# Split expert operands of the first token pass, kept in device memory for the second and third pass

## What was changed

In the first pass the split operands of each unit, high and low parts side by side, are also written to device memory (`kept1`: 14 blocks of 128x128 fp32 in two parts, 1.835 MB a unit; `kept2`: 1.049 MB a unit). In the second and third pass SyncE loads them straight into the high and low tiles. TensorE then waits for these loads, and GpSimd and ScalarE do not split or sum weights there. The load of raw weights in the first pass waits until the tile has been written out. The first load of the second pass stands in SyncE's program behind the writes of the last unit.

```diff
+    kept1 = nc.dram_tensor("kept1", [UNITS, P, 2 * OPS * 2 * P], fp32, kind="Internal").ap()
+    kept2 = nc.dram_tensor("kept2", [UNITS, P, 2 * 2 * DM], fp32, kind="Internal").ap()
...
             def first_weights(V, e, s):
                     wait_alone(sp, p_done, V * OPS - OPS)
+                    wait_alone(sp, e_out[r], e * (16 * UE // 2) + 16 * (s // 2))
...
+            def keep_first(V, e, s):
+                wait_alone(sp, e_split, V + 1)
+                sp.dma_start(rows_of(kept1, e, s), f(ehl[s % 2][:, :, :, :, :]).rearrange("p l a c f -> p (l a c f)")
+                             ).then_inc(e_out[s % 2], 16)
+
+            def keep_second(V, e, s):
+                wait_alone(sp, f_split, V + 1)
+                sp.dma_start(rows_of(kept2, e, s), f(fhl[s % 2][:, :, :, :]).rearrange("p l c d -> p (l c d)")
+                             ).then_inc(f_out[s % 2], 16)
+
+            def first_again(p, e, s):
+                V = unit_number(p, e, s)
+                wait_alone(sp, p_done, V * OPS - OPS)
+                if isinstance(V, int) and V < UNITS + 2:
+                    sp.wait_ge(e_out[s % 2], 16 * UNITS // 2)
+                sp.dma_start(f(ehl[s % 2][:, :, :, :, :]).rearrange("p l a c f -> p (l a c f)"), rows_of(kept1, e, s)
+                             ).then_inc(e_back[s % 2], 16)
+
+            def second_again(p, e, s):
+                V = unit_number(p, e, s)
+                wait_alone(sp, z_done, V * TH - TH)
+                if isinstance(V, int) and V < UNITS + 2:
+                    sp.wait_ge(f_out[s % 2], 16 * UNITS // 2)
+                sp.dma_start(f(fhl[s % 2][:, :, :, :]).rearrange("p l c d -> p (l c d)"), rows_of(kept2, e, s)
+                             ).then_inc(f_back[s % 2], 16)
...
+            with sp.Fori(1, E) as e:
                 for s in range(UE):
-                    V = unit_number(p, 0, s)
-                    first_weights(V, 0, s)
...
+                    V = unit_number(0, e, s)
+                    first_weights(V, e, s)
+                    keep_first(V - 1, *before_of(e, s, 1))
+                    second_weights(V - 1, *before_of(e, s, 1))
+                    keep_second(V - 2, *before_of(e, s, 2))
+            keep_first(UNITS - 1, E - 1, UE - 1)
+            second_weights(UNITS - 1, E - 1, UE - 1)
+            keep_second(UNITS - 2, E - 1, UE - 2)
+            keep_second(UNITS - 1, E - 1, UE - 1)
+            for p in range(1, PASSES):
+                for s in range(UE):
+                    first_again(p, 0, s)
+                    if s:
+                        second_again(p, 0, s - 1)
+                    elif p > 1:
+                        second_again(p - 1, E - 1, UE - 1)
+                    if s == 2:
                         outputs(p - 1, 0, 3)
                         outputs(p - 1, 3, 3)
                 with sp.Fori(1, E) as e:
                     for s in range(UE):
-                        V = unit_number(p, e, s)
-                        first_weights(V, e, s)
-                        second_weights(V - 1, e if s else e - 1, (s - 1) % UE)
-            second_weights(PASSES * UNITS - 1, E - 1, UE - 1)
+                        first_again(p, e, s)
+                        second_again(p, *before_of(e, s, 1))
+            second_again(PASSES - 1, E - 1, UE - 1)
...
             def hidden(V, s, p, opens, back=None):
-                pe.wait_ge(e_split, V + 1)
+                if back is None:
+                    pe.wait_ge(e_split, V + 1)
+                else:
+                    wait_alone(pe, e_back[r], back * 16 + 16)
```

More of the change, by code:

```diff
@@ L151, in attention_moe_moe_kernel @@
         xw = sb("xw", [P, OPS, 2, NH], fp32, AT + XS)
-        eh, el, ew, fh, fl, fw, a21 = [], [], [], [], [], [], []
+        ehl, eh, el, ew, fhl, fh, fl, fw, a21 = [], [], [], [], [], [], [], [], []
         at = W0
         for r in range(2):
[L155 to L158, removed]
+            ehl.append(sb(f"ehl{r}", [P, 2, OPS, 2, P], fp32r, at))
+            eh.append(ehl[r][:, 0, :, :, :])
+            el.append(ehl[r][:, 1, :, :, :])
+            ew.append(sb(f"ew{r}", [P, OPS, 2, P], fp32, at + OPS * 2 * P * 4))
+            a21.append(sb(f"a21_{r}", [P, 2, P], fp32, placed[f"ehl{r}"]))
             at = placed[f"a21_{r}"]
@@ L162, in attention_moe_moe_kernel @@
         for r in range(2):
[L163 to L166, removed]
+            fhl.append(sb(f"fhl{r}", [P, 2, 2, DM], fp32r, at))
+            fh.append(fhl[r][:, 0, :, :])
+            fl.append(fhl[r][:, 1, :, :])
+            fw.append(sb(f"fw{r}", [P, 2, DM], fp32, at + 2 * DM * 4))
+            at = placed[f"fhl{r}"]
         xt = sb("xt", [P, 4, 2, NH], fp32, at)
@@ L242, in attention_moe_moe_kernel @@
         f_in = [sem(f"f_in{r}") for r in range(2)]
+        e_out = [sem(f"e_out{r}") for r in range(2)]
+        f_out = [sem(f"f_out{r}") for r in range(2)]
+        e_back = [sem(f"e_back{r}") for r in range(2)]
+        f_back = [sem(f"f_back{r}") for r in range(2)]
         e_chain = sem("e_chain")
@@ L436, in unit_number, with fetched @@
             return e * UE + (p * UNITS + s)
+        def fetched(p, e, s):
+            return e * (UE // 2) + ((p - 1) * UNITS + s) // 2
         @block.sync
@@ L537, in second_weights, with rows_of @@
                     wait_alone(sp, z_done, V * TH - TH)
+                    wait_alone(sp, f_out[r], e * (16 * UE // 2) + 16 * (s // 2))
                 sp.dma_start(fw[r][:, :, :],
                              w2f[bass.ds(e * F2 + f0, UX), :].rearrange("(c p) d -> p c d", p=P)).then_inc(f_in[r], 16)
+            def rows_of(kept, e, s):
+                return kept[bass.ds(e * UE + s, 1), :, :].rearrange("o p n -> p (o n)")
+            def keep_first(V, e, s):
[20 more added lines that the diff above has]
+                             ).then_inc(f_back[s % 2], 16)
             def outputs(p, t, n):
@@ L546, in outputs, with before_of @@
                              z_sb[:, p % 2, t:t + n, :]).then_inc(out_sem, 16)
-            for p in range(PASSES):
-                for s in range(UE):
-                    V = unit_number(p, 0, s)
-                    first_weights(V, 0, s)
-                    if V:
-                        second_weights(V - 1, 0 if s else E - 1, (s - 1) % UE)
-                    if p and s == 2:
+            def before_of(e, s, n):
+                return (e, s - n) if s >= n else (e - 1, s - n + UE)
+            for s in range(UE):
+                first_weights(s, 0, s)
+                if s:
+                    keep_first(s - 1, 0, s - 1)
+                    second_weights(s - 1, 0, s - 1)
+                if s > 1:
+                    keep_second(s - 2, 0, s - 2)
+            with sp.Fori(1, E) as e:
+                for s in range(UE):
+                    V = unit_number(0, e, s)
[8 more added lines that the diff above has]
+            for p in range(1, PASSES):
+                for s in range(UE):
+                    first_again(p, 0, s)
+                    if s:
+                        second_again(p, 0, s - 1)
+                    elif p > 1:
+                        second_again(p - 1, E - 1, UE - 1)
+                    if s == 2:
                         outputs(p - 1, 0, 3)
@@ L711, in weights @@
                 if not ends:
-                    sums(V + 1, (s + 1) % UE, e * (UE // 2) + (p * UNITS + s + 1) // 2)
+                    sums(V + 1, (s + 1) % UE, e * (UE // 2) + (s + 1) // 2)
             sums(0, 0, 0)
-            for p in range(PASSES):
+            for s in range(UE):
+                weights(0, 0, s)
+            with pool.Fori(1, E - 1) as e:
                 for s in range(UE):
[L717 to L730, removed]
+                    weights(0, e, s)
+            for s in range(UE):
+                if s == 0:
+                    pool.wait_ge(y_free, LAST_Y + 2)
+                    pool.wait_ge(xs_lo, len(XPARTS))
+                if s < 2:
+                    mixture(1, 2 * s, xt)
+                    mixture(1, 2 * s + 1, xt)
+                weights(0, E - 1, s, s == UE - 1)
+            second_lo(UNITS - 1, UE - 1)
+            for p in range(2, PASSES):
+                pool.wait_ge(xs_lo, p * len(XPARTS))
+                for i in range(4):
+                    mixture(p, i, xt)
         @block.tensor
@@ L885, in product, with hidden @@
                 done.then_inc(p_done, 1)
-            def hidden(V, s, p, opens):
+            def hidden(V, s, p, opens, back=None):
                 r = s % 2
                 start = isinstance(V, int) and V == 0
-                pe.wait_ge(e_split, V + 1)
+                if back is None:
+                    pe.wait_ge(e_split, V + 1)
+                else:
+                    wait_alone(pe, e_back[r], back * 16 + 16)
                 if not start:
@@ L922, in hidden, with tokens @@
                 product(at5, r, S4, B22, False)
-            def tokens(V, s):
+            def tokens(V, s, back=None):
                 r = s % 2
```

(19 more changed lines are left out.)

## The program it belongs to

```python
N, D, E, F = (2304, 512, 8, 1024)
for e in range(E):
    h = np.maximum(x @ w1[e], 0.0)
    ye = h @ w2[e]
    out += P[:, e:e + 1] * ye
```

## The kernel as it stood

| | |
|---|---|
| time, median of 3 | 2030.39 us (2029.41 to 2031.12) |
| span of the profiled execution | 2027.2 us |
| TensorE busy | 2017.9 us (100%) |
| VectorE, ScalarE, GpSimd busy | 1291.4, 792.9, 1307.4 us |
| chain that ended last | PE 97%; L936 (tokens) 38%, L882 (hidden) 34% |
| GpSimd: el L692, fl L702 | 472.4 and 274.8 us |
| granted TensorE clock | 1.000 |
| busy share of the 16 DMA engines, 1050 to 1400 us | 0.23, at 68 GB/s |
| most that a 3 us slice moved, 960 to 1080 us | 363 GB/s, while the output of the first pass was written |
| TensorE waits listed from 760 us on | none |
| GpSimd in 2000 to 2007 us | idle, while TensorE ran 42 matmuls |

### One profiled run, no edit

How to read it: one execution, slowest core, us unless ns; L and a number is a source line. 1 busy time by engine, 2 the same in 40 slices (tenths; PEclk the granted TensorE clock), 3 DMA queues, 4 the chain that set the end, 5 groups by cost and what they waited for, 6 DMA issues and landing times.

```text
span 2027.2 us, 35864 instructions
## 1 busy us (share of the span) xinstructions
PE 2017.9 (100%) x11800; PEld 1855.5 (92%) x11800; DVE 1291.4 (64%) x2700; ACT 792.9 (39%) x1571; POOL 1307.4 (64%) x1883
## 2 busy tenths in 40 slices
PE   9999999999999999999999999999999999999999
PEld 6999999999989899999999999999899999999998
DVE  8877768756585655655675556555666655565555
ACT  7665656544333323333342333233333333332331
POOL 5545555565567666667777666767867676667673
PEclk9999999999999999999999999999999999999999
DMA  5544535223122222222232222222223222222221
GB/s 153 134 109 121 128 99 131 77 76 91 46 69 63 73 62 72 63 72 63 73 100 67 68 67 72 62 72 62 72 63 104 64 72 63 72 71 64 72 63 63
DMA packets 178081, 161.45 MB, mean 80 GB/s; under 512 B 28992, under 2 KB 127808, under 8 KB 177984
## 3 DMA queue, kind: packets, MB, share of 16 engines
q1 hardware_dynamic: 177696, 159.93, 28.2%
q10 hardware_dynamic: 288, 0.30, 0.1%
HBM read 155.47 MB, written 4.72 MB: 79 GB/s over the span
## 4 chain that ended last, share of the span: by engine, by line
PE 97%; DVE 2%; ACT 1%; issue 0%; DVEq 0%; ACTq 0%
PE bank L936 38%; PE bank L882 34%; PE bank L815 10%; PE bank L822 10%; PE bank L806 1%; PE bank L768 1%; PE bank L780 1%; PE bank L764 0%; PE bank L738 0%; PE bank L788 0%; DVE prob L1278 0%; ACT prob L1017 0%; PE bank L956 0%; DVE gl L1403 0%; DVE z_sb L1442 0%
## 5 line engine op out<-in xcount | busy, mean ns | idle before, releaser
L692 POOL TENSOR_TENSOR el<-ew,eh 128x256 fp32r<-128x256 f32 x672 | 472.4, 738 | 295.0 <-ACT eh L1001 295.0
L1451 DVE SCALAR_TENSOR_TENSOR z_sb<-bank,gate,z_sb 128x512 f32<-128x512 f32 x540 | 404.1, 749 | 251.7 <-PE bank L936 251.7
L882 PE MATMUL bank<-xh,eh 128*128 128x384 f32 x1344 | 450.4, 335 | 0.0
L882 PE MATMUL bank<-xh,el 128*128 128x384 f32 x1344 | 450.2, 335 | 0.0
L936 PE MATMUL bank<-fh,gl 128*128 128x512 f32 x1152 | 450.1, 391 | 0.0
L936 PE MATMUL bank<-fl,gh 128*128 128x512 f32 x1152 | 449.9, 391 | 0.0
L882 PE MATMUL bank<-xl,eh 128*128 128x384 f32 x1344 | 449.6, 335 | 0.0
L936 PE MATMUL bank<-fh,gh 128*128 128x512 f32 x1152 | 449.0, 390 | 0.4 <-DVE z_sb L1442 0.4
L702 POOL TENSOR_TENSOR fl<-fw,fh 128x256 fp32r<-128x256 f32 x384 | 274.8, 747 | 137.3 <-ACT fh L1001 136.9
L1001 ACT ACTIVATE p<-bank 128x384 f32<-128x384 f32 x96 | 47.2, 492 | 668.9 <-PE bank L882 668.9
L607 POOL TENSOR_TENSOR wl<-stage,wh 128x256 fp32r<-128x256 f32 x256 | 200.7, 804 | 137.0 <-ACT wh L1001 135.9
(11 more groups left out here) (126 smaller groups left out, 2931.8 us busy)
## 6 DMA issues: line engine op xcount, KB each, us to landing
fw<-in_moe_w_dram SPq DMA_DIRECT2D x96, 512.0 KB, 3.7
ew<-in_moe_w_dram SPq DMA_DIRECT2D x96, 256.0 KB, 2.8
stage<-in_moe_w_in_dram SPq DMA_DIRECT2D x64, 256.0 KB, 2.9
stage<-in_moe_w_out_dram SPq DMA_DIRECT2D x64, 256.0 KB, 2.6
a<-in_moe_w_dram SPq DMA_DIRECT2D x96, 128.0 KB, 2.7
ew<-in_moe_w_dram SPq DMA_DIRECT2D x96, 128.0 KB, 2.9
acc<-in_k_dram SPq DMA_DIRECT2D x24, 288.0 KB, 4.5
acc<-in_q_dram SPq DMA_DIRECT2D x24, 288.0 KB, 4.7
```

Source lines behind the costliest of these rows:

```text
L692: last = pool.tensor_tensor(el[r][:, a, :, :], ew[r][:, a, :, :], f(eh[r][:, a, :, :]), ALU.subtract)
L882: done = pe.matmul(ps, w[r][:, a, kc, :], x[:, b, kc, :], start=(first and kc == 0 and w is eh and x is xh), stop=(kc == 1 and w is el), s ...
L1451: dve.scalar_tensor_tensor(out=z, in0=ps, scalar=weight, in1=z, op0=ALU.mult, op1=ALU.add).then_inc(z_free, 1)
```

## A guess before measuring

TensorE was taken to bound the expert passes. The 2030.4 us before, plus 12 us of stop at the first turn, minus 1 us back, made about 2042 us, range 2035 to 2052.

## Measured

New time over old: 1.0062, so slower.

The changed kernel takes 2042.56 us (2042.31 to 2042.6, 4 runs) against 2030.02 us of the kernel before beside it: 12.5 us more, ratio 1.0062, 95% interval 1.0047 to 1.0076.

A forecast was written before the change was run, and what follows sets the result against it.

The forecast's parts named there:

- The removed work was hidden: Later two passes: splitting taken off GpSimd was hidden behind TensorE, so at most 1 to 3 us come back.
- The traffic fits: First pass: raw loads and added writes take 11.5 of a unit's 15.5 us; later passes fit better.
- About 12 us at the turn: From first to second pass: TensorE stands about 12 us, once, until its next operands land near 1035.
- Wait for the split: First turn: GpSimd ends the last unit's w2 split at 1024.5, while hidden had started at 1023.09.
- Write of 1.05 MB: First turn: SyncE writes the last unit's w2 operands before issuing the next load; 3 us.
- Load with its latency: First turn, behind the write: load of 1.84 MB in 5 us and some 2 us of latency.
- The second turn: From second to third pass: no such write stands before the load; no stop was counted.
- The slow clock: Behind the stop at the first turn: a lower granted clock could add a little; no row showed one.
- The strongest rival: Stop of only 7 us, and 64 units each 0.15 us faster, 10 us in all; near 2027 us; chance of faster 0.04.

## Looking back

### Why the prediction was right

**The outcome and its cause.** 2042 us was forecast and 2042.56 measured, 12.5 us slower. The main cause is one stop of TensorE at the turn from the first to the second pass, 10.8 us in the profile: the load of its next operands is issued behind a write that must wait until the last unit's w2 has been split. The half-speed matmuls behind the stop add 2.2 us. With that load alone moved ahead of the write and its wait (the mended turn), it went out 14 us before TensorE needed it, and the kernel took 2030.06 us against 2029.82 us (ratio 0.9999, 0.9989 to 1.0008).

**"The removed work was hidden": right.** Some 680 us of GpSimd and 163 us of ScalarE went away. (The forecast named only the 747 us of subtractions over three passes, of which two thirds are 498 us; the sums of w1 blocks, 284 us over three passes, fell away with them.) TensorE ran 4279 matmuls in 850 us of the later passes in both kernels. The forecast of at most 1 to 3 us back, with 1 us in the sum, was too kind: with the turn mended, the second and third pass took 0.13 us less in the trace, and the time equals the old one. Halving the load traffic too gave 2029.19 us against 2030.07 us (ratio 0.9996, 0.9986 to 1.0005), with the same 0.13 us in the trace.

**"The traffic fits": right, and its limit was shown.** The forecast was 11.5 us of transfers in a unit of 15.5 us; the DMA share was 0.69, which is 10.7 us. On top of the mended turn, one more write of 1.84 MB a unit (share 0.98) gave 2029.98 us, and 2.88 MB more (share 1.02) 2086.21 us. Traffic cost nothing at a share of 0.98 and all of its excess once a unit's transfers (17.3 us) were longer than the unit (15.5 us).

**"About 12 us at the turn": right in sum, its terms shared out differently.**

- Wait for the split: forecast 1.4 us (1024.5 - 1023.09), measured 1.3 us from TensorE's end at 1023.73 to the issue of the write at 1025.05, and 0.44 us more until the load could be issued.
- Write of 1.05 MB: forecast 3 us ahead of the load, measured 1.3 us. With the 0.44 us by which it puts off the load's issue that is 1.7 us; issued behind the load it cost 1.7 us too. So its place did not matter, and the wait ahead of both did: with the two merely swapped after the same wait the stop was 10.9 us and the time 2043.35 us.
- Load with its latency: forecast 5 + 2 us, measured 7.8 us with all else held. Cut into seven pieces with each product waiting for its own, it shortened the stop to 7.2 us and the time to 2038.06 us.
- The stop: 1.3 + 0.44 + 7.8 + 1.3 = 10.8 us. The forecast's own terms, 1.4 + 3 + 5 + 2, make 11.4 us; it rounded them up to 12. A second profile of the changed kernel had a stop of 11.8 us, since GpSimd ended the last split a microsecond later. The second turn has no such write, and no wait for a load is listed there, as was forecast.

**The slow clock: named, not priced.** Over the stop the granted clock fell from 1.00 to 0.50, that is from 2.4 to 1.2 GHz, and about 15 matmuls behind it started 0.32 instead of 0.173 us apart: 2.2 us. With 56 matmuls that nobody reads put into the stop, the real ones ran at 0.17 us from the first, at a clock of 1.000. The Trainium skill ("TensorE: Matmul & The Clock Gate", section "Part 1: The HAM clock gate") says that idleness drops the clock to half and activity restores it; the rows agree. The forecast's sum was 12 - 1 = 11 us and 12.5 were measured. That the two lie so close is in part luck. The stop was put 1.2 us too long, the clock's 2.2 us were left out, and 0.9 of the 1 us counted back never came. With every term as measured the sum is 10.8 + 2.2 - 0.1 = 12.9 us; the 0.4 us to the 12.5 of the medians is less than the scatter of the runs (the kernel before took 2029.41 to 2031.12 us).

**The other side.** The strongest rival wanted a stop of 7 us and 0.15 us gained in each of 64 units. A stop of 7.2 us can be had with the load in pieces, but no gain per unit: the later passes are 0.13 us shorter over 63 units.

No version run here is faster than the kernel before. The mended turn equals it and leaves GpSimd without work in two of three passes, but nothing of its work stood on TensorE's path.

### What to carry to other kernels

Taking work off engines that hide behind a full one buys nothing, however many microseconds it is; the price is paid where the new dependence sits. When data that used to be loaded anew now comes through memory from a producer in the same kernel, read the issue queue in program order at the place where the producer's last item meets the consumer's first: a load that is ready must not stand behind a wait for something later. Price a stop of TensorE with the half-speed matmuls that follow it.

### What the runs showed of the hardware

- A write of 1.05 MB issued right behind a load of 1.84 MB delayed its landing by 1.7 us (9.5 instead of 7.8 us from issue to first use), as much as the same write ahead of it with its 0.44 us of issue; loads issued behind changed at most 0.1 us.
- Loads in rows of 14 KB ran at 430 GB/s in the last 2 us of the stop, with the 16 engines full. TensorE made its 2217 matmuls in 440 us also while transfers ran at 372 GB/s and a DMA share of 0.98.
- The granted clock was also at half behind a stop of 7.2 us. Behind the stops of 7.2 to 11.8 us between 11 and 18 matmuls of 384 columns ran 0.147 us slower each, which makes 1.6 to 2.7 us.
